# Input layers of a convolution and two feed-forward layers: the half-used product of 64 channels on half the array's rows, two blocks side by side

### What is the reference?

```python
# x: (4, 4096, 192) fp32; w_in: 192 x 2048; w_out: 2048 x 192
out = np.einsum('hk,bskhg->bshg', softmax(weight), x_unf)   # causal convolution over 7 taps
x = out.reshape(B * S, D)                                   # 16384 tokens x 192 channels
h = x @ w_in_1;  x = (h - np.tanh(h)) @ w_out_1
h = np.maximum(x @ w_in_2, 0.0);  return (h * h) @ w_out_2
```

### Which lines change?

The product with `w[:, 3]` (what is left of the weights) is made with 64 rows instead of 128: block 0 with rows 0 to 63 and block 1 with rows 64 to 127, each at its own position in the array and into its own PSUM bank. For that `a_twin` holds the rounded part of the 64 channels on both halves; `a_rest` is as before, but its upper half comes from one more copy of 64 rows on ScalarE, and its lower half is subtracted from the twin. The two 64-row products of a step come first, then the two 128-row ones. The lo x lo term of the 64 channels, which was contained before, is no longer computed.

```diff
+        a_twin = [sb(f"a{n}_twin", [P, TILE], F32R) for n in (1, 2)]
...
             def rest_products(layer, j, ops):
-                rest, w = a_rest[ops], win[layer]
+                rest, twin, w = a_rest[ops], a_twin[ops], win[layer]
                 for b in range(PER_STEP):
-                    dst = ph[:, j % 2, b]
+                    rows = slice(REST * b, REST * (b + 1))
                     f = slice((PER_STEP * j + b) * P, (PER_STEP * j + b + 1) * P)
-                    nc.tensor.matmul(dst, w[:, 2, f], rest[:], start=False, stop=False)
-                    mm = nc.tensor.matmul(dst, w[:, 3, f], rest[:], start=False, stop=True)
+                    nc.tensor.matmul(ph[:, j % 2, b], w[rows, 3, f], twin[rows, :], start=False, stop=False,
+                                     tile_position=(REST * b, 0))
+                for b in range(PER_STEP):
+                    f = slice((PER_STEP * j + b) * P, (PER_STEP * j + b + 1) * P)
+                    mm = nc.tensor.matmul(ph[:, j % 2, b], w[:, 2, f], rest[:], start=False, stop=True)
                 mm.then_inc(h_ready, 1)
...
             def round_in_rest(t):
                 sc.wait_ge(conv_step, N_CONV * (t + 1))
-                copy(a_rest[0][:], conv[:, 1], in_rounded)
+                copy(a_twin[0][:], conv[:, 1], in_rounded)
+                copy(a_rest[0][0:REST, :], conv[0:REST, 1], in_rounded)
...
             def low_rest(ops, full, rounded, split, t):
 
-                ve.wait_ge(rounded, 2 * t + 2)
-                second = a_rest[ops][REST:P, :]
-                nc.vector.tensor_tensor(second, full[REST:P, 1], second.bitcast(F32),
+                ve.wait_ge(rounded, 3 * t + 3)
+                nc.vector.tensor_tensor(a_rest[ops][REST:P, :], full[REST:P, 1], a_twin[ops][REST:P, :].bitcast(F32),
                                         ALU.subtract).then_inc(split, 1)
```

More of the change, by code:

```diff
@@ L524, in round_mid @@
                 copy(a_hi[ops][:], mid[:, 0], mid_rounded)
-                copy(a_rest[ops][:], mid[:, 1], mid_rounded)
+                copy(a_twin[ops][:], mid[:, 1], mid_rounded)
+                copy(a_rest[ops][0:REST, :], mid[0:REST, 1], mid_rounded)
             def copy_res(t):
@@ L620, in low_main @@
             def low_main(ops, full, rounded, split, t):
-                ve.wait_ge(rounded, 2 * t + 1)
+                ve.wait_ge(rounded, 3 * t + 1)
                 nc.vector.tensor_tensor(a_lo[ops][:], full[:, 0], a_hi[ops][:].bitcast(F32),
```

### What did one profiled run look like?

One profiled execution on the slowest core, in us unless ns is written; L12 is line 12 of the kernel. 1 busy time (PEld: TensorE's weight loads), 2 busy tenths in 40 slices (PEclk: granted clock), 3 DMA queues, 4 the chain that ended last, 5 costly groups with the idle time before them and its releaser, 6 DMA issues.

```text
span 2438.6 us, 31544 instructions
## 1 busy us (share of the span) xinstructions
PE 2408.1 (99%) x11972; PEld 2054.2 (84%) x11972; DVE 1649.7 (68%) x1638; ACT 1326.1 (54%) x1640; POOL 68.1 (3%) x57
## 2 busy tenths in 40 slices
PE   6999999999999999999999999999999999999999
PEld 4788888888888888888888888888888888888888
DVE  8767666667666676666667666766667666666655
ACT  4555555555555555555555555555555555555554
POOL 8200000000000000000000000000000000000000
PEclk9999999999999999999999999999999999999999
DMA  4000000000000000000000000000000000000000
GB/s 126 21 13 1 13 13 13 13 13 0 13 13 13 13 0 13 13 13 13 0 13 13 13 13 13 0 13 13 13 13 0 13 13 13 13 7 11 1 7 14
DMA packets 57377, 32.75 MB, mean 13 GB/s; under 512 B 18448, under 2 KB 55312, under 8 KB 57360
## 3 DMA queue, kind: packets, MB, share of 16 engines
q1 hardware_dynamic: 57360, 32.51, 4.6%
HBM read 19.92 MB, written 12.58 MB: 13 GB/s over the span
## 4 chain that ended last, share of the span: by engine, by line
PE 97%; DVE 2%; ACT 0%; issue 0%; DMA 0%; SPq 0%; DVEq 0%; ACTq 0%
PE py L335 16%; PE ph L275 10%; PE ph L284 10%; PE ph L276 10%; PE ph L277 10%; PE ph L285 10%; PE py L337 7%; PE py L318 5%; PE py L315 5%; PE py L316 5%; PE py L317 5%; PE py L314 5%; DVE conv L647 1%; PE py L347 1%; DVE g_lo L617 1%; PE py L350 0%
## 5 line engine op out<-in xcount | busy, mean ns | idle before, releaser
L617 DVE TENSOR_TENSOR g_lo<-g,g_hi 128x1024 fp32r<-128x1024 f32 x512 | 633.5, 1237 | 368.1 <-ACT g_hi L443 239.0
L449 ACT ACTIVATE act<-ph 128x1024 f32<-128x1024 f32 x512 | 525.7, 1027 | 505.9 <-PE ph L285 505.1
L335 PE MATMUL py<-wout,g_hi 128*128 128x384 f32 x2048 | 597.8, 357 | 0.3 <-DVE g_lo L617 0.3
L337 PE MATMUL py<-wout,g_lo 128*128 128x192 f32 x2048 | 512.5, 250 | 0.0
L610 DVE SCALAR_TENSOR_TENSOR g<-ph,act 128x1024 f32<-128x1024 f32 x256 | 313.6, 1225 | 217.0 <-ACT act L449 217.0
L462 ACT ACTIVATE g_hi<-act 128x1024 fp32r<-128x1024 f32 x256 | 272.3, 1064 | 285.8 <-PE py L337 201.2
L608 DVE TENSOR_TENSOR g<-ph,act 128x1024 f32<-128x1024 f32 x256 | 313.3, 1224 | 168.3 <-ACT act L449 168.3
L275 PE MATMUL ph<-a_hi,win 128*128 128x512 f32 x1024 | 413.4, 404 | 6.1 <-DVE a_lo L623 5.4
L284 PE MATMUL ph<-a_rest,win 128*128 128x512 f32 x1024 | 409.2, 400 | 4.1 <-DVE a_rest L630 4.1
L276 PE MATMUL ph<-a_hi,win 128*128 128x512 f32 x1024 | 407.7, 398 | 0.0
L277 PE MATMUL ph<-a_lo,win 128*128 128x512 f32 x1024 | 406.4, 397 | 0.0
(11 more groups left out here) (58 smaller groups left out, 1867.3 us busy)
## 6 DMA issues: line engine op xcount, KB each, us to landing
out_y<-y_out SPq DMA_DIRECT2D x32, 384.0 KB, 3.2
x_main<-in_x SPq DMA_DIRECT2D x32, 256.0 KB, 3.0
x_rest<-in_x SPq DMA_DIRECT2D x32, 128.0 KB, 2.9
raw_out<-in_moe_w_out SPq DMA_DIRECT2D x8, 384.0 KB, 4.4
raw_in<-in_moe_w_in SPq DMA_DIRECT2D x8, 256.0 KB, 3.4
raw_in<-in_moe_w_in SPq DMA_DIRECT2D x16, 128.0 KB, 3.7
taps_raw<-in_weight SPq DMA_DIRECT2D x1, 0.2 KB
```

The source lines that it names most:

```text
L335: nc.tensor.matmul(py[:, c, 0:2 * channels], g_hi[:, j % 2, toks], wout[1][:, f, :], start=f == 0, stop=False)
L337: mm = nc.tensor.matmul(py[:, c, 0:channels], g_lo[:, j % 2, toks], wout[1][:, f, 0:channels], start=False, stop=f == blocks - 1)
L449: nc.scalar.activation(act[:, j % 2], src, ACT.Relu if layer else ACT.Tanh).then_inc(act_ready, 1)
L617: nc.vector.tensor_tensor(g_lo[:, j % 2], g[:, j % 2], g_hi[:, j % 2].bitcast(F32), ALU.subtract).then_inc(g_lo_ready, 1)
```

### How fast was the old version?

| | before |
|---|---|
| time, median of 3 (lowest to highest) | 2441.2 us (2441.2 to 2442.16) |
| span of the profiled execution | 2438.6 us |
| TensorE busy with matmuls | 2408.1 us (99%), 11972 of them |
| TensorE busy with weight loads | 2054.2 us (84%) |
| VectorE busy | 1649.7 us (68%) |
| ScalarE busy | 1326.1 us (54%) |
| mean granted TensorE clock | 0.997 of full speed |

### Did it help?

Change in run time: +3.4%.

| | before | after |
|---|---|---|
| time, median of 3 | 2441.2 us | 2523.57 us (2522.73 to 2523.76) |
| span of the profiled execution | 2438.6 us | 2521.4 us |
| mean granted TensorE clock | 0.997 | 0.996 |

The ratio after to before is 1.0336, 95% interval 1.0318 to 1.0355: 82.4 us slower, which is 82.4 / 512 = 0.161 us a step. The granted clock differs by 0.001, so the time was not lost to the clock.

The account below looks back on a forecast made before the run. The prediction took TensorE to bound the kernel: 2441 us, less 119 us for one slot saved in each of 512 steps, plus 82 us for changes of array shape, gives 2404 us, range 2320 to 2520.

Parts of the forecast that it names:

- TensorE bounds the kernel: Whole kernel: the chain of waits is 97% TensorE, and each product of the 64 remaining channels takes a 0.23 us slot.
- the two 64-row products run side by side and save one slot: Each of 512 steps: two low-weight products become a side-by-side pair, saving one slot of 0.233 us, 119 us in all.
- no overlap: The pair in each step: the halves do not overlap, nothing is saved, changes of shape are paid; slower overall had 0.43.
- each change of shape costs half of 0.16 us: TensorE, twice a step between 128 and 64 rows: 0.08 us each, 0.16 us a step, 82 us added.
- The way to a slower kernel: Both changes in each step cost 0.16 us: 2486 us, some 2520 if weight loads can't run ahead; slower overall 0.43.
- ScalarE's extra copies cost nothing in the steps: ScalarE, one more 64-row copy for each layer and tile: counted as nothing, since ScalarE still waited 0.26 us for TensorE.
- The later start of the first tile: Start of the first tile: a delay of under 1 us was expected.

### Why was the prediction wrong?

The main cause of the measured outcome: TensorE changes between its 128-row and its 64-row shape twice in each of 512 steps, and one change costs 0.19 us. No weight load runs ahead across a change, and 0.19 us is as long as one load. Reordered so that there are four changes a step instead of two, with no two products side by side in either, the kernel went from 2639.1 to 2835.0 us, 0.191 us for each change; with the same number of products but half of the changes (the pairs of two steps done together) it took 2423.0 us instead of 2523.6, 0.393 us for each visit to the 64-row shape. A visit a step is 512 x 0.393 = 201 us, against 119 us saved by one slot less: 82 us slower, as measured (2441.2 to 2523.6 us).

Point by point:

- That TensorE bounds the kernel and a slot (from the start of one product of 512 columns to the start of the next) is 0.233 us: right. With the two narrow products left out altogether the kernel fell to 2218.0 us, near the 2202 that two slots a step make (2441.2 less 512 x 2 x 0.233); the chain of waits is 97% TensorE after as before.
- That the two 64-row products run side by side and save one slot, 119 us: right. With both put on the same rows the kernel took 2639.1 us, 115.5 more than with them side by side. The prediction also named no overlap as one way to a slower kernel; that did not happen. It called that end "a bit smaller" than 2486 to 2520 us, which its own terms do not give: with nothing saved and two changes paid, 82 to 164 us come on top of 2441, 2523 to 2605 us.
- That each change of shape costs half of 0.16 us, the overlap of two neighbouring products, 82 us in all: this is the step that failed, and it turned a slower kernel into a forecast that leaned to faster. The term was mis-sized: it is 0.39 us a step instead of 0.16, about 200 us instead of 82. The whole overlap, 0.16 us, was no upper bound, since it left out the weight load (0.18 to 0.19 us), which in the kernel before was hidden beside the product ahead. The trace shows it in two parts. The first product of a new shape begins 0.33 us after the start of the last one of the old shape, 0.10 later than in a plain slot. Its load begins only with it and not one slot before it, and it is recorded 0.49 us long instead of 0.39 to 0.40, another 0.10. Both parts are there in both directions. With both narrow products on the same rows, 65 rows for each instead of 64 take both parts away: the kernel then takes 2443.3 us and not 2639.1.
- The way to a slower kernel, both changes at the full 0.16 us (2486 us) and loads that can't run ahead, up to some 2520 us: of this the loads are what the trace shows. A full 0.16 us on top of the load is not seen: 0.16 + 0.19 for each change would be 0.70 us a step, and 0.39 was measured. The step from 2486 to 2520 had no working behind it, so that it ends close to the 2523.6 us is luck. The kernel before held what was needed to price it: its load of 0.19 us began at 1004.12 and the product that it is for at 1004.36, so a load that has to wait for the product ahead costs its own length again, 2 x 0.19 = 0.38 us a step, as an estimate, where only 0.233 could be won.
- That ScalarE's extra copies cost nothing in the steps: right within what can be seen. An extra copy adds about 0.5 us on ScalarE, and before its next work on a step's sums ScalarE still waits 1.24 us for TensorE. The later start of the first tile was put too low: TensorE's one wait for the first `a_rest` went from 4.1 to 6.5 us, 2.4 us instead of the under 1 us expected.

The Trainium skill, "TensorEngine Tiling (Array Packing)", section Key Properties, says that a change of the tiling mode, as against one of the tile, drains TensorE. The runs agree that the change of mode costs and the change of tile does not: each change took 0.19 us, and a second pair in the same stay took 0.23 us, one slot for two products. That the array is drained at the change they do not show. The same section says that different tiles load and multiply in parallel; the pair of which both products start within 5 ns and are over in 0.49 us agrees.

The Trainium skill, "TensorE: Matmul & The Clock Gate", section The mechanism, says in its list of what overlaps that a weight load overlaps a matmul in flight only if its row group differs, and a few lines before that TensorE also pulls a load ahead when it goes to the background weight buffer. The runs do not bear the first out for this kernel: with both narrow products on rows 0 to 63 the second added no more than a plain slot of 0.24 us, so that its load cost nothing more, and the loads of neighbouring full products run a slot ahead. They fit the second. The measurement decides.

What stays open is why no load runs ahead across a change. In the run with four changes a step a load began 0.24 us, one slot, after the end of the load before it, so the lost hiding of a load of 0.18 to 0.19 us accounts for all of the 0.191 us, and the parts of 0.10 us are how the recorded starts and lengths split it. But this is argued from equal lengths: the ends of matmuls are modelled, and no run changed the length of a load or of a product, so a partly emptied array that happens to cost as much is not ruled out.

### What carries over to other kernels?

Count the changes of the array's shape, not the rows saved. One cost 0.19 us here, so a visit to the half-row shape (0.39 us) has to save at least two full slots of 512 columns (0.233 us each) to pay; one pair saves one slot. With two pairs in one stay the kernel took 2423.0 us, 0.8% less than before, but with the second pair added into the wrong step's sum; a kernel that keeps the sums right was not measured. So narrow products may be worth packing where several pairs can be put together, and 512 columns and loads of 128 columns are the only sizes that were tried.

### What was unexpected of the hardware?

One row decides it: two products of 64 rows on the same half took the kernel to 2639.1 us, the same two with 65 rows to 2443.3 us. And the cost is nearly the same in both directions: where narrow and full products alternate, each begins 0.42 to 0.43 us after the one before it, a full one after a narrow one as well as a narrow one after a full one.
